# Score matmuls of the small levels by four quarters of 32 keys instead of two halves of 64

## The chip, the cores and the metric

One core of one Trainium2 chip. The metric is the time of one execution on the device in microseconds; each version is run several times, and the median is compared. Engines are named TensorE (PE in the rows; its weight loads are PEld), VectorE (DVE), ScalarE (ACT), GpSimd (POOL) and SyncE (SP).

## The reference

A gated linear attention over 4 batches, 8 heads, 768 positions and head size 48 feeds a weighted sum of 4 expert layers, and that feeds a product layer:

```python
f = 1.0 / (1.0 + np.exp(-f_logit))
for t in range(S):
    state = f[:, :, t, :, None] * state + k_t v_t^T     # per head, 48 x 48
    y[:, :, t] = q_t @ state
x = y as [B * S, H * D]                                  # 3072 x 384
out = sum_e p[:, e] * (relu(x @ w1[e]) @ w2[e])          # 4 experts, 384 -> 1024 -> 384
result = ((out @ m2w1) * (out @ m2w2)) @ m2w3 @ m2w_out  # 384 -> 1024 -> 1024 -> 384
```

All of it is float32.

## The kernel before

**Attention.** Heads go in pairs, 16 pairs in all (4 batches of 4). A pair's q, k and gates lie on 112 partitions (`ROWS`: the two heads at 0 to 47 and 64 to 111). The 768 positions are 6 chunks of 128. Inside a chunk the scores come level by level, `LEVELS` = 1, 2, 4, 8, 16, 32, 64: at a level of a size, positions are cut into blocks of that size, and the queries of each second block meet the keys of the block before it. So at level `size` a query needs only keys of its own group of 2 x `size` positions. For a level, TensorE (the `level` stage of `tensor_program`) makes keys x queries products for all 6 chunks into two PSUM banks, 3 chunks a bank; then VectorE scales q and k by the gates for the next level (lines 836 and 838) and takes out of the banks what the level's mask marks (`copy_predicated`, line 857, once a bank); GpSimd multiplies the gates at the block ends (line 995). The next level's matmuls wait for the scaled q and k (`qk_scaled`) and for their banks to be read (`selected`, in `wait_bank`).

Levels 1 to 32 go by two halves of 64 keys (line 578): a half of the keys is the stationary operand, 112 x 64, the moving one is the queries of that half's blocks, 2 heads x 32 = 64 columns, and the result goes to 64 partitions of the bank. That is 12 matmuls a level. In the trace each float32 matmul stands as two MATMUL records and two LDWEIGHTS records, so 24 of each. Level 64 takes whole chunks (line 569, 6 matmuls of 128 columns). After the levels come the transposed keys (line 589), the state update (600), the outputs y (616, 620) and the turn of y to the layout of the layers (628).

**Layers.** All large products go through `products` (lines 455 to 457): each float32 operand is split into a high and a low part, and three matmuls of 384 columns make one product. A step of an expert layer is 9 such matmuls of `first` into a `hps` bank, the ReLU split on ScalarE and VectorE (`h_low`, line 938), and 9 of `second` into `acc`.

**Order.** `schedule` writes one list of stages, and each engine runs its own part of it in this order. In the first stage (to about 127 us) the four pairs of batch 0 run, two at a time, with the preparation of the weights between them. In the second, each expert step of batch b carries one step of the attention of batch b + 1 behind its 18 matmuls: `qk_scale`, seven levels, `k_turn`, `update`, `y`. This happens for batches 1 to 3 (levels at 150 to 325, 490 to 665 and 830 to 1003 us); the last batch's layers run alone. In the first pair of each batch, `diag_step` also loads six chunks of q and k (`qn_sb`, `kn_sb`) through one buffer, GpSimd multiplies them (line 987) and VectorE sums them (line 811).

The weights are split by ScalarE (line 750) and GpSimd (line 1019).

Of the kernel before, what the change touches and what calls it, by code (L numbers as in the profile page):

```python
# [12 lines left out]
P = 128  # L13
LEVELS = [1, 2, 4, 8, 16, 32, 64]
NL = len(LEVELS)
HALF = P // 2
# [216 lines left out]
def build(nc, qT, kT, fT, q_nat, k_nat, v_nat, probs, w1, w2, m2w1, m2w2, w3T, w_out, masks_in, ident_in, own_head_in, outT):  # L233
# [5 lines left out]
    ROWS = 64 + D  # L239
# [19 lines left out]
    with ExitStack() as ctx:  # L259
# [49 lines left out]
        def slot_of(n):  # L309
            return n if n < 3 else (n - 3) % 2  # L310
# [143 lines left out]
        def products(eng, bank, l_hi, l_lo, r_hi, r_lo, start, stop):  # L454
            eng.matmul(bank, l_hi, r_hi, start=start, stop=False)  # L455
            eng.matmul(bank, l_hi, r_lo, start=False, stop=False)  # L456
            return eng.matmul(bank, l_lo, r_hi, start=False, stop=stop)  # L457
# [91 lines left out]
        def tensor_program(pe):  # L549
            for stage, args in plan:  # L550
                if stage == "level":
                    n, li = args
                    size, slot = LEVELS[li], slot_of(n)
                    QQK = slots[slot][0]
                    K = QQK[:, 2, :]
# [7 lines left out]
                    right = QQK[0:ROWS, 0:2, :].rearrange("p t (c m two i) -> p t c m two i", c=CH, two=2, i=size)  # L563
                    for c in range(CH):
                        j = c % HC
                        bank = bank_of["level", n, li, c // HC]
                        if size == HALF:
                            out = bank[:, j * P:(j + 1) * P].rearrange("p (t m i) -> p t m i", t=2, i=size)
                            mm = pe.matmul(out, K[0:ROWS, c * P:(c + 1) * P], right[:, :, c, :, 1, :], start=True, stop=True)
                            continue  # L570


                        blocks = HALF // size // 2
                        for half in range(2):
                            rows, ms = slice(half * HALF, (half + 1) * HALF), slice(half * blocks, (half + 1) * blocks)
                            out = bank[rows, j * P:(j + 1) * P].rearrange("p (t m i) -> p t m i", t=2, i=size)[:, :, ms, :]
                            keys = K[0:ROWS, c * P + half * HALF:c * P + (half + 1) * HALF]
                            mm = pe.matmul(out, keys, right[:, :, c, ms, 1, :], start=True, stop=True)  # L578
                    mm.then_inc(level_done.sem, 1)
                elif stage == "k_turn":  # L580
                    n, = args
                    K = slots[slot_of(n)][0][:, 2, :]
# [9 lines left out]
                elif stage == "update":  # L592
# [6 lines left out]
                    for c in range(CH - 1):  # L599
                        mm = pe.matmul(bank_of["update", n][0:ROWS, c * UD:(c + 1) * UD], kT_sb[n % 2][:, c, :],  # L600
                                       vy_sb[:, c, hp * UD:(hp + 1) * UD], start=True, stop=True)
                    mm.then_inc(update_done.sem, 1)
                elif stage == "y":
# [6 lines left out]
                    for t in range(2):  # L610
                        wait_bank(pe, ("y", n, t))
                        bank = bank_of["y", n, t]
                        for j in range(HC):
                            c = t * HC + j
                            if c:
                                pe.matmul(bank[:, j * UD:(j + 1) * UD], q_b[0:ROWS, c - 1, :], state[0:ROWS, c - 1, :],  # L616
                                          start=True, stop=False)
                            for a in range(2):
                                vc = slice((2 * hp + a) * D, (2 * hp + a + 1) * D)
                                mm = pe.matmul(bank[:, (2 * j + a) * D:(2 * j + a + 1) * D], sc[:, c, a, :], vy_sb[:, c, vc],  # L620
                                               start=c == 0, stop=c == 0 or a == 1)
# [9 lines left out]
                elif stage == "w34_product":  # L631
                    ft, part = args
# [6 lines left out]
                    for k in range(part * FT // 2, (part + 1) * FT // 2):  # L639
                        lc, rc = ft % 3 * F + k * P, k * DM  # L640
                        mm = products(pe, bank, w3_hi[:, lc:lc + P], w3_lo[:, lc:lc + P],
                                      wo_hi[:, rc:rc + DM], wo_lo[:, rc:rc + DM], k == 0, k == FT - 1)
                    if part:
                        mm.then_inc(w34_done.sem, 1)
                elif stage == "first":
                    t, = args
                    b, g, tb, ft = steps[t]
                    half, fl = divmod(ft, FH)
                    hi, lo = wr[half]
                    xh, xl, cols = (x_hi, x_lo, slice(tb * TB, (tb + 1) * TB)) if g < E else (x2_hi, x2_lo, slice(0, TB))  # L650
                    for which in range(1 if g < E else 2):
# [16 lines left out]
                        for k in range(KT):  # L668
                            if ft == 0 and g == 0:
                                pe.wait_ge(x_lo_made.sem, x_lo_made.at(b, k, tb))  # L670
                            if ft == 0 and g == E and which == 0:
                                pe.wait_ge(x2_lo_made.sem, x2_lo_made.at(b, tb, k))
                            wc = which * W_A + k * FH * P + fl * P
                            mm = products(pe, hps[bank_no][:, 0:TB], hi[:, wc:wc + P], lo[:, wc:wc + P],
                                          xh[:, k, cols], xl[:, k, cols], k == 0, k == KT - 1)
# [4 lines left out]
                elif stage == "second":  # L680
                    t, = args
                    b, g, tb, ft = steps[t]
                    half, fl = divmod(ft, FH)
# [4 lines left out]
                    for m in range(KT):  # L688
# [14 lines left out]
                        mm = products(pe, acc[m][:, 0:TB], w_hi, w_lo, hi[:, :], lo[:, :], ft == 0, ft == FT - 1)  # L703
# [342 lines left out]
        @block.tensor  # L1046
        def _(eng):
            tensor_program(eng)
# [28 lines left out]
```

## Time and profile before

| | us |
|---|---|
| median of 3 runs (1446.87 to 1448.59) | 1447.45 |
| the profiled execution | 1446.87 |
| its span, first to last instruction | 1445.0 |

The profiled execution is the fastest of the three; 1.87 us of it lie around the span. In the rows, "busy" is the union of an engine's instructions. A matmul record lasts from its start to a modelled end and overlaps the next ones, so what a row of matmuls costs is seen from start to start. Lines are those of the kernel before; in the changed kernel, lines below the edit stand one lower in the file (line 578 becomes 579).

### The profile page before, as it was taken

To read this page: it belongs to the slowest core of one execution; us is meant where nothing else is said; L and a number is where in the kernel's file an instruction comes from. 1 tells how busy PE (TensorE), PEld (TensorE's weight loads), DVE (VectorE), ACT (ScalarE), POOL (GpSimd) and SP (SyncE) were. 2 spreads that over 40 slices of the span, in tenths; PEclk is the share of its full clock that TensorE was granted. 3 is DMA by queue.
4 is the path that set the end of the run, shared out by engine and by line. 5 is a ranking of instruction groups with operands and counts; after the bars stand their busy time and mean duration, and the time that the engine had idled before them with its cause. 6 is when DMAs were issued, how large, how long until landed. Compare 5 with 4: busy or idle time off the path is not lost.

```text
span 1445.0 us, 23603 instructions
## 1 busy us (share of the span) xinstructions
PE 1369.8 (95%) x9880; PEld 1332.8 (92%) x9880; DVE 719.0 (50%) x1190; ACT 365.4 (25%) x662; POOL 496.4 (34%) x420
## 2 busy tenths in 40 slices
PE   3778899999999999999999999999999999999998
PEld 2778799989999899999999989998999999999998
DVE  8997765763333567665233377667223222222222
ACT  1112222212232312121333312121223223223321
POOL 3312433444340425262441243253523134234310
PEclk9999999999999999999999999999999999999999
DMA  7421623031120533130311252211212032123100
GB/s 192 127 72 45 202 67 102 25 100 41 59 88 17 173 91 93 32 114 11 99 44 44 72 184 69 80 45 56 72 49 66 18 115 84 38 76 99 44 1 33
DMA packets 68361, 109.80 MB, mean 76 GB/s; under 512 B 5152, under 2 KB 43168, under 8 KB 68256
## 3 DMA queue, kind: packets, MB, share of 16 engines
q1 hardware_dynamic: 68256, 108.30, 24.8%
q8 instruction: 78, 1.28, 0.4%
q14 instruction: 27, 0.22, 0.0%
HBM read 103.51 MB, written 4.77 MB: 75 GB/s over the span
## 4 chain that ended last, share of the span: by engine, by line
PE 76%; DVE 9%; DMA 5%; POOL 5%; issue 2%; SPq 2%; ACT 1%; POOLq 0%; DVEq 0%; ACTq 0%
PE hps L455 13%; PE hps L457 12%; PE hps L456 12%; PE acc L455 10%; PE acc L457 10%; PE acc L456 10%; DMA kn_sb<-k_nat 5%; PE ring L578 2%; PE ring L620 2%; DVE scores L857 2%; POOL w_half_lo L1019 2%; DVE qqk_sb L836 2%; PE ring L616 1%; POOL qn_sb L987 1%; DVE qqk_sb L838 1%
## 5 line engine op out<-in xcount | busy, mean ns | idle before, releaser
L1019 POOL TENSOR_TENSOR w_half_lo<-raw,w_half_hi 128x768 fp32r<-128x768 f32 x156 | 291.3, 1871 | 368.9 <-ACT w_half_hi L750 368.8
L455 PE MATMUL hps<-x_hi,w_half_hi 128*128 128x384 f32 x1152 | 401.0, 348 | 8.6 <-POOL w_half_lo L1019 3.2
L457 PE MATMUL hps<-x_hi,w_half_lo 128*128 128x384 f32 x1152 | 387.2, 336 | 0.0
L456 PE MATMUL hps<-x_lo,w_half_hi 128*128 128x384 f32 x1152 | 387.1, 336 | 0.0
L776 ACT ACTIVATE h_hi<-hps 128x384 fp32r<-128x384 f32 x256 | 126.0, 492 | 726.8 <-PE hps L457 726.8
L938 DVE SCALAR_TENSOR_TENSOR h_lo<-hps,h_hi 128x384 fp32r<-128x384 f32 x256 | 141.6, 555 | 242.3 <-ACT h_hi L776 242.3
L457 PE MATMUL acc<-h_hi,w_half_lo 128*128 128x384 f32 x768 | 257.1, 335 | 0.0
L455 PE MATMUL acc<-h_hi,w_half_hi 128*128 128x384 f32 x768 | 256.7, 334 | 0.0
L456 PE MATMUL acc<-h_lo,w_half_hi 128*128 128x384 f32 x768 | 256.7, 334 | 0.0
L455 PEld LDWEIGHTS hps<-x_hi,w_half_hi 128*128 128x128 f32 x1152 | 217.1, 188 | 17.5 <-issue 7.9
L456 PEld LDWEIGHTS hps<-x_lo,w_half_hi 128*128 128x128 f32 x1152 | 217.3, 189 | 0.0
L457 PEld LDWEIGHTS hps<-x_hi,w_half_lo 128*128 128x128 f32 x1152 | 217.1, 188 | 0.0
L836 DVE TENSOR_TENSOR qqk_sb<-qqk_sb,f_sb 112x768 f32<-112x768 f32 x105 | 124.3, 1184 | 62.7 <-PE ring L578 48.1
L455 PEld LDWEIGHTS acc<-h_hi,w_half_hi 128*128 128x128 f32 x768 | 144.4, 188 | 0.0
L457 PEld LDWEIGHTS acc<-h_hi,w_half_lo 128*128 128x128 f32 x768 | 144.3, 188 | 0.0
L456 PEld LDWEIGHTS acc<-h_lo,w_half_hi 128*128 128x128 f32 x768 | 144.3, 188 | 0.0
L932 DVE TENSOR_TENSOR h_f<-hps,a_sb 128x384 f32<-128x384 f32 x64 | 35.7, 557 | 196.2 <-PE hps L457 172.1
L750 ACT CAST w_half_hi<-raw 128x768 fp32r<-128x768 f32 x160 | 132.1, 828 | 0.7 <-DMA raw<-w 0.7
L857 DVE COPY_PREDICATED scores<-masks,ring 128x384 f32<-128x384 int32 x202 | 129.8, 703 | 0.0
L578 PEld LDWEIGHTS ring<-qqk_sb 112*64 112x64 f32 x2004 | 70.5, 144 | 64.1 <-issue 29.4
L1026 POOL TENSOR_TENSOR x_acc<-weighted,x_acc 128x384 f32<-128x384 f32 x72 | 78.9, 1125 | 134.1 <-DVE weighted L974 134.1
L578 PE MATMUL ring<-qqk_sb 112*64 112x64 f32 x2004 | 82.2, 233 | 43.6 <-DVE scores L857 23.1
(107 smaller groups left out, 1325.2 us busy)
## 6 DMA issues: line engine op xcount, KB each, us to landing
raw<-w SPq DMA_DIRECT2D x64, 768.0 KB, 4.5
raw<-m2w SPq DMA_DIRECT2D x16, 768.0 KB, 4.5
p_bc<-probs_dram SPq DMA_DIRECT2D x16, 384.0 KB, 3.7
vy_sb<-v_nat SPq DMA_DIRECT2D x4, 1152.0 KB, 10.7
qn_sb<-q_nat SPq DMA_DIRECT2D x24, 192.0 KB, 2.4
kn_sb<-k_nat SPq DMA_DIRECT2D x24, 192.0 KB, 2.6
outT<-x_acc SPq DMA_DIRECT2D x8, 576.0 KB, 3.2
f_sb<-fT SPq DMA_DIRECT2D x30, 144.0 KB, 3.1
```

Source lines behind the costliest of these rows:

```text
L455: eng.matmul(bank, l_hi, r_hi, start=start, stop=False)
L456: eng.matmul(bank, l_hi, r_lo, start=False, stop=False)
L457: return eng.matmul(bank, l_lo, r_hi, start=False, stop=stop)
L578: mm = pe.matmul(out, keys, right[:, :, c, ms, 1, :], start=True, stop=True)
L750: act.copy(wr[half][0][:, cols], raw[:, cols]).then_inc(w_hi_made.sem, 1)
L776: act.activation(h_hi[:, :], hps[t % 2][:, 0:TB], ACT.Relu).then_inc(h_hi_made.sem, 1)
L836: dve.tensor_tensor(v[:, 0:2, :, 1, :], v[:, 0:2, :, 1, :], left.unsqueeze(1).to_broadcast([ROWS, 2, m, hb]), ALU.mult)
L857: dve.copy_predicated(out, mask, data).then_inc(selected.sem, 1)
L932: dve.tensor_tensor(hf, hps[1][:, 0:TB], a, ALU.mult).then_inc(ab_done.sem, 1)
L938: dve.scalar_tensor_tensor(lo[:, :], hps[t % 2][:, 0:TB], 0.0, hi[:, :].bitcast(F32), ALU.max, ALU.subtract).then_inc(h_lo_made.sem, 1)
L1019: pool.tensor_tensor(lo[:, cols], raw[:, cols], hi[:, cols].bitcast(F32), ALU.subtract).then_inc(w_lo_made.sem, 1)
L1026: pool.tensor_tensor(xa, weighted[:, m, :], xa, ALU.add).then_inc(summed.sem, 1)
```

## The change

At levels 1, 2, 4, 8 and 16 a chunk goes by four quarters of 32 keys. A quarter's stationary operand is 112 x 32, its moving operand 2 x 16 = 32 columns, and its result goes to 32 partitions of the bank; `tile_position` names the column of the array at which the quarter begins. Level 32 stays at two halves, level 64 at whole chunks.

```diff
@@ -570,12 +570,13 @@
                             continue
 
 
-                        blocks = HALF // size // 2
-                        for half in range(2):
-                            rows, ms = slice(half * HALF, (half + 1) * HALF), slice(half * blocks, (half + 1) * blocks)
+                        parts = 2 if size == 32 else 4
+                        width, blocks = P // parts, HALF // size // parts
+                        for part in range(parts):
+                            rows, ms = slice(part * width, (part + 1) * width), slice(part * blocks, (part + 1) * blocks)
                             out = bank[rows, j * P:(j + 1) * P].rearrange("p (t m i) -> p t m i", t=2, i=size)[:, :, ms, :]
-                            keys = K[0:ROWS, c * P + half * HALF:c * P + (half + 1) * HALF]
-                            mm = pe.matmul(out, keys, right[:, :, c, ms, 1, :], start=True, stop=True)
+                            keys = K[0:ROWS, c * P + part * width:c * P + (part + 1) * width]
+                            mm = pe.matmul(out, keys, right[:, :, c, ms, 1, :], start=True, stop=True, tile_position=(0, part * width))
                     mm.then_inc(level_done.sem, 1)
                 elif stage == "k_turn":
                     n, = args
```

Nothing is moved to another place. TensorE's list before, at a level of the second stage (`acc` and `hps` are banks of the layers, `ring` of the attention, `qqk_sb` holds q and k; a count stands behind a row that repeats):

```order
L456 MATMUL acc<-h_lo,w_half_hi 128x384
L457 MATMUL acc<-h_hi,w_half_lo 128x384
L578 MATMUL ring<-qqk_sb 64x2x32 x12
L455 MATMUL hps<-x_hi,w_half_hi 128x384
L456 MATMUL hps<-x_lo,w_half_hi 128x384
```

and in the changed kernel:

```order
L456 MATMUL acc<-h_lo,w_half_hi 128x384
L457 MATMUL acc<-h_hi,w_half_lo 128x384
L579 MATMUL ring<-qqk_sb 32x2x16 x24
L455 MATMUL hps<-x_hi,w_half_hi 128x384
L456 MATMUL hps<-x_lo,w_half_hi 128x384
```

Twice as many matmuls stand in the same place, each with half the keys and half the queries; the columns that stream through the array for a chunk are 2 x 64 before and 4 x 32 after. 80 levels (16 pairs x 5) change, 960 matmuls come in addition. Waits and semaphores are the same.

## Rows read from the trace of the kernel before

**Rows 1.** The page, busy time by engine, and the chain's shares by engine.

```profile
PE 1369.8 (95%) x9880; PEld 1332.8 (92%) x9880; DVE 719.0 (50%) x1190; ACT 365.4 (25%) x662; POOL 496.4 (34%) x420
...
PE 76%; DVE 9%; DMA 5%; POOL 5%; issue 2%; SPq 2%; ACT 1%; POOLq 0%; DVEq 0%; ACTq 0%
```

**Rows 2.** Windows by stage: window, its length, each engine's busy time, PEclk, DMA.

```profile
16.00:127.00 111.00, 83.15 (x900) 77.00 (x897) 102.99 (x159) 18.67 (x29) 29.01 (x41) 0.97 0.42 117
127.00:1001.00 874.00, 846.10 (x6388) 817.14 (x6388) 480.46 (x784) 220.14 (x402) 325.23 (x280) 1.00 0.26 79
1001.00:1445.00 444.00, 438.20 (x2567) 436.43 (x2563) 124.12 (x234) 124.23 (x228) 135.77 (x91) 1.00 0.18 57
```

**Rows 3.** Timeline of TensorE around one level of the second stage: start, us, instruction, count.

```profile
158.17 0.34 PE L457 MATMUL acc<-h_hi,w_half_lo 128*128 128x384 f32 x1
158.44 0.92 PE L578 MATMUL ring<-qqk_sb 112*64 112x64 f32 x24
159.29 0.44 PE L455 MATMUL hps<-x_hi,w_half_hi 128*128 128x384 f32 x1
159.57 0.34 PE L456 MATMUL hps<-x_lo,w_half_hi 128*128 128x384 f32 x1
159.75 0.35 PE L457 MATMUL hps<-x_hi,w_half_lo 128*128 128x384 f32 x1
```

**Rows 4.** Line 578 in that level (min/median/max ns), and its first two records.

```profile
L578 PE MATMUL ring<-qqk_sb x24: 218/220/273, 158.4 to 159.1; 112*64 112x64 f32 x24
...
158.44 0.28 PE L578 MATMUL ring<-qqk_sb 112*64 112x64 f32 x2
```

**Rows 5.** Other float32 matmuls: a size-64 level, two of 48 columns, their durations.

```profile
229.37 1.50 PE L569 MATMUL ring<-qqk_sb 112*128 112x128 f32 x12
...
193.97 0.32 PE L620 MATMUL ring<-vy_sb,scores 128*128 128x48 f32 x2
...
L620 PE MATMUL ring<-vy_sb,scores x2: 203/238/273, 194.0 to 194.0; 128*128 128x48 f32 x2
```

**Rows 6.** TensorE's sequencer: the waits ahead of and behind one level's 12 matmuls.

```profile
L444 PEldq EVENT_SEMAPHORE  x1: 51/51/51, 304.8 to 304.8; - x1
...
L667 PEldq EVENT_SEMAPHORE  x1: 51/51/51, 305.1 to 305.1; - x1
...
304.92 0.48 PE L578 MATMUL ring<-qqk_sb 112*64 112x64 f32 x9 [0.85 <-DVE scores L857]
```

**Rows 7.** The chain that ended last, 127 to 335 us: start, us, what.

```profile
150.69 12.26 DMA kn_sb<-k_nat
...
204.20 0.87 PE ring L578 x24
205.10 1.51 DVE qqk_sb L836
...
208.73 0.59 DVE h_lo L938
...
212.75 0.85 PE ring L578 x24
...
225.33 0.85 PE ring L578 x24
229.53 1.34 PE ring L569 x12
...
264.87 0.92 PE ring L578 x24
...
296.38 4.53 POOL x_acc L1026 x3
300.91 4.63 POOL w_half_lo L1019 x2
...
323.41 0.85 PE ring L578 x24
```

**Rows 8.** The chain's shares by line, 127 to 1001 us.

```profile
by line: PE hps L455 12.2%; PE hps L457 11.0%; PE hps L456 11.0%; PE acc L457 8.9%; PE acc L456 8.9%; PE acc L455 8.9%; DMA kn_sb<-k_nat 7.4%; PE ring L578 3.8%; PE ring L620 3.1%; POOL w_half_lo L1019 2.9%; DVE qqk_sb L836 2.1%; DVE scores
```

**Rows 9.** The chain, 0 to 127 us: pieces of line 578.

```profile
53.58 0.57 PE hps L578 x12
54.14 0.35 PE ring L578 x12
...
116.07 0.57 PE hps L578 x12
116.64 0.35 PE ring L578 x12
```

**Rows 10.** Windows of two level steps, as rows 2.

```profile
208.20:212.50 4.30, 4.19 (x44) 3.86 (x42) 4.30 (x6) 1.22 (x2) 2.35 (x2) 1.00 0.26 47
216.70:220.90 4.20, 4.20 (x44) 3.85 (x42) 3.37 (x6) 1.21 (x2) 2.21 (x3) 1.00 0.25 48
```

## The prediction

> **What bounds the kernel now.** I read the page first: TensorE is busy 95% of the span, and the chain that ended last runs on TensorE for 76% of it [rows 1]. So time taken off TensorE counts, but only where the chain runs through it. The stages differ [rows 2]. From 16 to 127 us VectorE is busy 102.99 of 111 us and TensorE 83.15: there VectorE is the bound. From 127 to 1001 us, where 60 of the 80 changed levels lie, TensorE is busy 846 of 874 us. After 1001 us no level runs, and nothing changes.
>
> The timeline of one level [rows 3] gives its price on a full TensorE. Two products of a layer lie 0.17 to 0.18 us apart. From the last product ahead of the level (158.17) to the second behind it (159.57) are 1.40 us, which would be 0.35 without the level: it costs 1.05 us. Of that 0.92 us are the 24 records themselves; what is lost when the array goes over to the halves and back stands as 0.27 us ahead of the level (158.17 to 158.44) and 0.28 behind (159.29 to 159.57), in place of 0.17 each.
>
> Inside the level the reader should see that the two halves already run side by side. One record lasts 0.22 us [rows 4], so 24 starts fill 0.92 - 0.22 = 0.70 us, some 0.059 us for each two. The first two records together last 0.28 us and the longest of the level 0.273 [rows 4]: they start within 0.01 us. A whole-array matmul of 128 columns needs (1.50 - 0.275) / 11 = 0.111 us from start to start [rows 5], that is two cycles a column at 2.4 GHz (0.107; the granted clock stands at 1.00 there [rows 2]) and 0.005. By the same reckoning 64 columns need 0.053 us, and 0.006 are left over. So the 0.059 us hold two records that stream together, each at the array's pace. That is the measured fact on which the change rests: halves do not take turns.
>
> **The change, part by part.** *The stream of a level.* 24 records in twos become 48 in fours, of 32 columns and 32 weight columns each. If four quarters run side by side as two halves do, a four needs 2 x 32 / 2.4 = 0.027 us of streaming and the same 0.006: 0.033 us. 12 fours make 0.40 us in place of 0.70, a gain of **0.30 us a level**. No row shows four quarters, nor a record of 32 columns. The bounds: at best the leftover shrinks to what the 48-column record has. That one follows the record before it by 0.32 - 0.273 = 0.047 us (0.04 to 0.05 by the rounding) against 0.040 of streaming [rows 5]; with 0.002 over, a four takes 0.029 us and the gain is 0.35. The shortest step between records of one column group that the trace shows is this 0.047; a four that could not go under 0.042 would leave 0.50 us a level and a gain of 0.20. The page TensorEngine Tiling (Array Packing) of the Trainium skill, in Available Configurations, has a mode of four tiles of 128 rows by 32 columns; no run here has shown it yet.
>
> *Issue.* 960 more matmuls are 1,920 more MATMUL records and as many weight loads. At the level at 304.92 us the sequencer passed the wait ahead of it at 304.8 and stood at the wait behind all 48 of its instructions at 305.1 [rows 6]: 0.3 us for 48, some 6 ns each (4 to 8 by the rounding), while the array worked until 304.92 + 0.92 = 305.84. The changed level has 96, so 0.4 to 0.8 us, 0.6 in the middle. Where TensorE is full this runs ahead under the products, so the array decides. Only at a level that TensorE has waited for could issue hold the stream at 0.6 us instead of 0.40; the chain has few of these (264.87 with its 0.92 is one [rows 7]). If issue set the pace everywhere at 0.58, the gain would be 0.12; that is my lower bound. I take 0.30, since it comes from the rows nearest to the case, the halves of the same line.
>
> *Change of mode, waits, semaphores.* As many as before, 0.1 us in and out as now; nothing added or removed. PSUM writes go to the same banks, and VectorE reads them as before.
>
> *How many levels lie on the chain.* Between 127 and 335 us the chain has 13 pieces of 24 records of line 578, from 204.20 to 323.41 [rows 7]. Three of them (225.33, 323.41 and the one between) are the last ahead of a level of 64 (229.53), so they are of size 32 and do not change: **10 of 20** count. Over the whole second stage the line holds 3.8% of 874 us [rows 8], 33.2 us; at 0.85 us a piece that is 39, so the other two batches have 13 each too: 30 levels. In the first stage the chain has four pieces of line 578; those at 53.58 and 116.07 [rows 9] are of size 16, the other two of size 32: 2 more. **32 x 0.30 = 9.6 us.**
>
> *The other 48, at nothing.* 18 lie in the first stage under VectorE's 102.99 us. In each batch, 5 lie in the first pair, where the chain is the load, multiply and sum of q and k through one buffer (from 150.69 [rows 7], six chunks, to 184 us): a shorter level only waits longer. 3 lie in the fourth pair under GpSimd (296.38 and 300.91, 9.2 us in a row), and 1 each in the second and third pair under VectorE (205.10 to 208.73). If that cover were gone, they would add at most 48 x 0.30 = 14 us; I see nothing that removes it. Where the gain stands, VectorE has to keep up: a step now takes 4.2 us, of which VectorE works 3.37 at the size-8 level [rows 10]; in a step of 3.9 it still has 0.5 us free. At the size-2 level it works 4.30 of 4.30; that step is already counted at nothing, but what VectorE is late there can eat part of the next level's gain.
>
> **Sum.** 1446.87 - 9.6 = 1437.3 us for the profiled execution; that one lies 0.6 under the median of its three runs, so the median goes to 1447.45 - 9.6 = **1437.9 us**. With 0.12 to 0.35 us a level the likeliest case spans 3.8 to 11.2 us, 1436.2 to 1443.6. A move of 0.2%, 2.9 us, is about what can be told from none.
>
> **The rivals.**
>
> *1. No gain at the array (0.19).* A record may not get shorter below some column count, four quarters may go two at a time, or issue may need 0.06 us for a four. For it: no record in the trace is under 48 columns, and that one has 0.047 us. At 0.05 + 0.006 a four takes 0.056 and the gain is 0.03 us x 32 = 1.0 us, 1446.5. Two at a time, 24 twos at 0.033 take 0.79 us: 0.09 x 32 = 2.9 us slower, 1450.3. Against it: the halves start within 0.01 us of each other, and the 48-column record is near its 0.040 of streaming. Beside this stands the Trainium skill, TensorEngine Tiling (Array Packing), section Instruction Overhead: a matmul has about 60 cycles of overhead on trn2, free size 1 takes as long as 60, and one should not take the tiling factor from a dimension that is small already. The change does just that, 64 columns to 32. By that rule a 32-column record would cost what one of 60 columns does, and by this estimate next to nothing would be gained; the 48-column row, at 0.047 us, does not settle it.
>
> *2. The quarters take turns (0.11), slower.* If four column groups cannot be fed at once, 48 records of 0.027 + 0.002 us go one behind the other: 1.39 us a level, 0.69 more than now. On 32 levels that is 22 us, 1469.5; levels now under VectorE come onto the chain as well, 45 of them give 31 us, 1478.5. It decides once a four takes over 0.066 us (0.79 us a level: +2.9 us). Against it: the halves show no such limit; for it: nothing shows that twice the streams can be read from the same tile.
>
> *3. The gain is given back to VectorE (0.05).* If of the 10 levels a batch the 4 next to a full VectorE step give nothing, 20 levels are left: 6.0 us, 1441.5.
>
> **How the numbers follow.** The forecast has 0.65. Faster by over 0.2%: the forecast, rival 3 and nothing of rival 1, 0.70. Within 0.2%: most of rival 1, 0.17. Slower: rival 2 and the two-at-a-time end of rival 1, 0.13. Range: the forecast's span with a little below, 1435.5, up to 1448.5 to take in rival 3 and the part of rival 1 that stays near the time of before: 0.65 + 0.05 + some 0.12 hold 0.8.
>
> **What the profile of the changed kernel would show.** A level of 48 records should stand on a timeline as some 0.62 us (0.40 of starts and a last record of 0.22), four of them starting within about 0.03 us, and the two products around it should be 1.1 us apart where they are 1.40 now. The chain should have the same ten levels a batch, each 0.3 us shorter, and the steps with VectorE at 3.37 us should take 3.9. Wrong: a level of 0.9 us (rival 1) or 1.6 us (rival 2); or short levels with new waits of TensorE for `scores` or `h_lo` behind them (rival 3). The first pair of each batch should take as long as now; if it gets shorter too, my count of 32 is too low.

## The result

| | median, us | runs | ratio to before, 95% interval |
|---|---|---|---|
| before | 1447.45 | 5, 1445.15 to 1449.74 | |
| after | 1441.26 | 5, 1437.92 to 1442.36 | 0.9946 [0.9931, 0.9961] |
| after, a second time (before beside it: 1446.95) | 1440.24 | 5, 1438.58 to 1441.70 | 0.9952 [0.9939, 0.9964] |

The changed kernel is 6.2 us faster by the medians (6.7 the second time), 0.5%; by the intervals 5.6 to 10.0 us (5.2 to 8.8). Forecast were 9.6 us, 1437.9, with a range from 1435.5 to 1448.5. The profiled execution of after is the fastest of its five (1437.92); its span is 8.9 us under that of before, so it overstates the median.

The page of after: the span, busy time by engine, the chain's shares, to be set beside [rows 1]:

```profile
span 1436.1 us, 27443 instructions
...
PE 1351.6 (94%) x11800; PEld 1315.8 (92%) x11800; DVE 722.5 (50%) x1190; ACT 365.1 (25%) x662; POOL 495.8 (35%) x420
...
PE 76%; DVE 9%; DMA 5%; POOL 4%; issue 2%; SPq 1%; ACT 1%; POOLq 0%; DVEq 0%; ACTq 0%
```

TensorE is busy 18.2 us less, with 1,920 more records on each of its two lines. Windows of the stages, in the columns of [rows 2] (the last ends with the span, at 1436):

```profile
16.00:127.00 111.00, 77.77 (x1315) 72.52 (x1316) 102.30 (x158) 18.58 (x29) 29.17 (x40) 0.94 0.42 118
127.00:1001.00 874.00, 842.77 (x7900) 814.19 (x7900) 490.52 (x796) 221.16 (x405) 325.25 (x283) 0.99 0.26 79
1001.00:1436.00 435.00, 429.29 (x2494) 427.61 (x2492) 117.84 (x223) 123.06 (x226) 135.07 (x89) 1.00 0.18 58
```

From 16 to 127 us TensorE is busy 77.77 us instead of 83.15, and VectorE, which sets the pace there, 102.30 instead of 102.99. The mean granted clock of TensorE there is 0.94 instead of 0.97. Both windows end at 127 us, so they cannot show whether the stage became shorter; the `k_turn` times below can.

The same level as in [rows 3], timeline of TensorE:

```profile
157.97 0.34 PE L457 MATMUL acc<-h_hi,w_half_lo 128*128 128x384 f32 x1
158.23 0.63 PE L579 MATMUL ring<-qqk_sb 112*32 112x32 f32 x48
158.79 0.44 PE L455 MATMUL hps<-x_hi,w_half_hi 128*128 128x384 f32 x1
159.07 0.34 PE L456 MATMUL hps<-x_lo,w_half_hi 128*128 128x384 f32 x1
```

and line 579 in it (min/median/max ns), with the first four records of the level:

```profile
L579 PE MATMUL ring<-qqk_sb x48: 192/196/217, 158.2 to 158.7; 112*32 112x32 f32 x48
```

```profile
158.23 0.24 PE L579 MATMUL ring<-qqk_sb 112*32 112x32 f32 x4
```

From 157.97 to 159.07 are 1.10 us; it was 1.40, and 1.10 was forecast. The 48 records take 0.63 us, of which 0.20 is the last one's own length: 0.43 us for 47 starts, 0.009 us each, 0.037 us for each four (forecast 0.033). The first four together last 0.24 us where one lasts 0.217, so all four start within some 0.02 us. Four quarters do run side by side. It is the same at a level that TensorE had waited for:

```profile
263.73 0.62 PE L579 MATMUL ring<-qqk_sb 112*32 112x32 f32 x48 [0.75 <-DVE scores L858]
```

What stands ahead of the level and behind it stayed, 0.26 and 0.28 us. The prediction put what these have above 0.17 us down to the change of mode. But around the level of 64 of [rows 5], which takes the whole array, the same steps are 0.18 us (229.19 to 229.37) and 0.26 (230.63 to 230.89); so most of what stands behind is there without a change of mode too.

**Where the gain is found and where it is not.** A good ruler is the start of the `k_turn` transposes of each pair (line 589, after: 590), which the timeline gives. The step from one to the next covers one pair; each number is the mean over batches 1 to 3, which differ by at most 0.08 us, save for the second pair of e5 (0.26):

| step that ends with pair | before | after | gain | quarters with e5's order | halves with e6's order | gain |
|---|---|---|---|---|---|---|
| second of a batch | 48.23 | 47.37 | 0.86 | 46.35 | 47.53 | 1.18 |
| third | 47.99 | 47.05 | 0.94 | 46.77 | 47.96 | 1.19 |
| fourth | 50.10 | 49.50 | 0.60 | 48.89 | 49.78 | 0.89 |
| sum | | | 2.40 | | | 3.26 |

The forecast had ten levels a batch, 3.0 us. 2.40 / 0.29 = 8 levels pay. Three batches make 7.2 us; the rest of the difference to 6.2 lies in what precedes them and in what varies from run to run. The last `k_turn` of batch 0 came at 131.1 us before, 131.4 after, and in later runs at 133.3 (after) and 134.5 (halves there, as before): over the ten profiles of this document it came at 130.5 to 134.5. The first stage varies by that much from run to run, and shows no gain.

**What TensorE waits for instead.** Waits of TensorE from 127 to 1001 us, before (who waited for whom, us in total, times, longest):

```profile
PE ring L578 <- DVE scores L857: 14.0, 15, 2.7
...
PE hps L455 <- DVE h_lo L938: 2.9, 11, 0.3
```

and after:

```profile
PE ring L579 <- DVE scores L858: 13.4, 16, 1.6
PE hps L455 <- DVE h_lo L939: 8.0, 19, 0.6
```

The wait for the banks (`scores`) is about as long as before. The one that grew is that of the first product of a layer step for `h_lo`, the low part that VectorE makes of the hidden layer: 2.9 us in 11 waits became 8.0 in 19. The chain of after, from 205 to 268 us, in the form of [rows 7], shows two places:

```profile
205.10 1.81 DVE qqk_sb L837
...
209.01 0.60 DVE h_lo L939
209.65 0.44 PE hps L455
...
255.20 0.58 PE ring L579 x42
...
260.82 0.98 DVE qqk_sb L837
261.81 1.29 DVE qqk_sb L839
263.10 0.96 DVE scores L858 x2
264.06 0.45 DVE h_lo L939
264.56 0.44 PE hps L455
...
267.95 0.56 PE ring L579 x42
```

In the third pair, the level of size 8 stood on the chain before (264.87 in [rows 7]). It stands there no more: now the chain goes from VectorE's gates (260.82, 261.81) through both copies (263.10) and `h_lo` (264.06) to the products on TensorE (264.56); the level of 263.73, shorter by 0.29 us, only made the products wait for `h_lo`. In the second pair the chain from 205.10 runs through `h_lo` (209.01) as it did in [rows 7], and its first piece takes 1.81 us where it took 1.51. That is what the level ahead of it had gained, given back. At this place after runs 0.3 us late (its `k_turn` of the pair before came at 185.91, that of before at 185.65), and its level ended 0.3 us sooner in the pair's own time, hence 205.10 in both. GpSimd's weight split, before and after,

```profile
203.96 1.83 POOL L1019 TENSOR_TENSOR w_half_lo<-raw,w_half_hi 128x768 fp32r<-128x768 f32 x1 [5.34 <-ACT w_half_hi L750]
```

```profile
204.26 1.84 POOL L1020 TENSOR_TENSOR w_half_lo<-raw,w_half_hi 128x768 fp32r<-128x768 f32 x1 [5.35 <-ACT w_half_hi L751]
```

ended at 205.79 and 206.10, and in both kernels VectorE's line 836 (837), begun under it, ended 0.8 us after it (206.61 and 206.91). So of ten levels a batch two are covered now: one by GpSimd's piece with VectorE under it, one by `h_lo`.

The starts of the levels on the timeline confirm it level by level. In the third pair levels 1 to 32 start at 251.79, 255.99, 260.19, 264.87, 269.04 and 273.24 us before, at 251.25, 255.13, 259.02, 263.73, 267.88 and 271.77 after. By how much the step from the start of a level to the start of the next became shorter, in us, median of batches 1 to 3 (e6 and e5 are the experiments below in which VectorE's order is changed):

| pair, kernels compared | level 1 | 2 | 4 | 8 | 16 |
|---|---|---|---|---|---|
| second, before and after | 0.15 | -0.15 | 0.23 | 0.29 | 0.31 |
| third | 0.31 | 0.31 | -0.03 | 0.02 | 0.31 |
| fourth | 0.00 | 0.01 | 0.00 | 0.29 | 0.31 |
| second, e6 (halves) and e5 (quarters) | 0.15 | 0.20 | 0.30 | 0.29 | 0.31 |
| third | 0.31 | 0.31 | -0.04 | 0.27 | 0.31 |
| fourth | 0.00 | 0.00 | 0.30 | 0.29 | 0.31 |

The ten levels that the forecast counted on the chain are 1, 4, 8 and 16 of the second pair, 1, 2, 8 and 16 of the third, 8 and 16 of the fourth. Eight of them pay; level 1 of the second pair (its 0.15 us is gone again at level 2) and level 8 of the third do not.

The step of [rows 10] that was to leave VectorE 0.5 us of 3.9, in after:

```profile
216.95:220.83 3.88, 3.88 (x67) 3.59 (x66) 3.60 (x6) 1.22 (x2) 2.23 (x3) 1.00 0.22 36
```

It has the length that was forecast, but VectorE works 3.60 us in it instead of 3.37: its line 837 begins earlier under GpSimd's piece and lasts longer for it.

### The profile page after: what moved, and what is told of

It is laid out like the page before. It is cut to its first block, busy times and chain, and to the rows that moved or that the text cites. A ratio compares the mean times of both kernels' runs of the same rounds, so it can differ in the third digit from the quotient of the medians.

```text
span 1436.1 us, 27443 instructions
## 1 busy us (share of the span) xinstructions
PE 1351.6 (94%) x11800; PEld 1315.8 (92%) x11800; DVE 722.5 (50%) x1190; ACT 365.1 (25%) x662; POOL 495.8 (35%) x420
## 4 chain that ended last, share of the span: by engine, by line
PE 76%; DVE 9%; DMA 5%; POOL 4%; issue 2%; SPq 1%; ACT 1%; POOLq 0%; DVEq 0%; ACTq 0%
PE hps L455 13%; PE hps L457 12%; PE hps L456 12%; PE acc L455 10%; PE acc L457 10%; PE acc L456 10%; DMA kn_sb<-k_nat 4%; DVE scores L858 3%; PE ring L621 2%; POOL w_half_lo L1020 2%; DVE qqk_sb L837 2%; PE ring L579 2%; PE ring L617 1%; DVE qqk_sb L839 1%; POOL qn_sb L988 1%
## 5 line engine op out<-in xcount | busy, mean ns | idle before, releaser
L837 DVE TENSOR_TENSOR qqk_sb<-qqk_sb,f_sb 112x768 f32<-112x768 f32 x105 | 129.1, 1230 | 50.4 <-PE ring L579 35.9
L996 POOL TENSOR_TENSOR f_sb<-f_sb 112x384 f32<-112x384 f32 (+6 forms) x105 | 47.5, 453 | 188.7 <-DVE qqk_sb L839 188.7
L579 PEld LDWEIGHTS ring<-qqk_sb 112*32 112x32 f32 (+1 forms) x3684 | 50.1, 117 | 65.8 <-issue 29.5
## 6 DMA issues: line engine op xcount, KB each, us to landing
qn_sb<-q_nat SPq DMA_DIRECT2D x24, 192.0 KB, 2.4
kn_sb<-k_nat SPq DMA_DIRECT2D x24, 192.0 KB, 2.6
```

The lines of the kernel that those rows point to most:

```text
L837: dve.tensor_tensor(v[:, 0:2, :, 1, :], v[:, 0:2, :, 1, :], left.unsqueeze(1).to_broadcast([ROWS, 2, m, hb]), ALU.mult)
L996: pool.tensor_tensor(ends[:, :, 1], ends[:, :, 0], ends[:, :, 1], ALU.mult).then_inc(f_product.sem, 1)
```

## The experiments

**e1: the changed kernel again**, on the same chip as e2 to e4.

> The changed kernel once more, beside the three others on the same chip. Its profiled execution had a span 8.9 us shorter than before, its median only 6.2. If the profiled one is an ordinary execution, this run again lies 6 to 9 us under the kernel before, in the same steps: about 0.8 us for each second pair of a batch, 0.9 for each third, 0.6 for each fourth. If the 8.9 us hold a lucky first pair of batch 2 (1.6 us there), this span is 7 to 8 us shorter.

Measured 1440.24 us, ratio 0.9952 [0.9939, 0.9964], profiled span 1439.9, 5.1 us under before. The three steady steps of a batch gave 0.8, 0.9 and 0.6 us again; the first pair of batch 2 gave 1.3 us once more, while batch 3's first pair lost 1.5. The span is 5.1 us shorter where 6 to 9, or 7 to 8 with a lucky first pair, were expected: that first pair and a first stage 2.2 us later than before (133.3 against 131.1) took it. So the steady part is sure, and first pairs and the first stage vary by 1 to 2 us from run to run.

**e2 and e3: one stage alone.** One line is changed in each (the comments are added here):

```diff
-                        parts = 2 if size == 32 else 4
+                        parts = 4 if size < 32 and n >= PAIRS else 2     # e2: batches 1 to 3
+                        parts = 4 if size < 32 and n < PAIRS else 2      # e3: batch 0
```

> Quarters only in batches 1 to 3, halves in batch 0. Theory: the whole gain comes in the second stage, and the first stage, where VectorE is the bound, gives some of it back through more time at the lower clock (the changed kernel is 0.3 us later than before at the second pair of batch 1, and its clock mean is 0.989 where it was 0.995). Then this is as fast as the changed kernel or up to 1.5 us faster, and its clock is near 0.993 or above. Rival: the first stage brings its own 0.6 to 1 us and the clock is chance; then this is about 1 us slower than the changed kernel and its clock is 0.989 too.

> Quarters only in batch 0, halves in the others. Theory: no gain, within 1 us of the kernel before or up to 1 us slower, with a lower clock mean than before in the stretch up to 160 us. Rival: 0.6 to 1 us faster than before.

e2: 1441.98 us, 0.9959 [0.9945, 0.9974]. e3: 1447.57 us, 1.0003 [0.9994, 1.0011]. Quarters in batch 0 bring nothing that can be measured, and the gain comes in the second stage, all of it as far as these runs can tell; my two levels of the first stage (0.6 us) were not found. But e2 did not come out as its theory said: it should have been as fast as e1 or faster, with a clock near 0.993. By the medians it is 1.7 us slower, which the intervals do not tell from none, and the clock of its six runs is 0.987 to 0.991, no higher than that of after (0.989 to 0.990). Over the stretch that contains the first stage the clock does differ. Windows from 16 to 160 us, columns as in [rows 2], of before, after, e3 and e2:

```profile
16.00:160.00 144.00, 108.24 (x1084) 100.41 (x1081) 122.84 (x189) 29.14 (x48) 40.49 (x50) 0.95 0.43 120
```

```profile
16.00:160.00 144.00, 104.02 (x1553) 97.13 (x1554) 122.86 (x188) 29.17 (x48) 40.48 (x49) 0.92 0.43 122
```

```profile
16.00:160.00 144.00, 104.69 (x1503) 97.65 (x1504) 121.36 (x188) 29.14 (x48) 39.53 (x49) 0.92 0.43 120
```

```profile
16.00:160.00 144.00, 105.94 (x1073) 98.71 (x1072) 121.66 (x187) 27.87 (x47) 38.05 (x49) 0.94 0.40 111
```

The mean granted clock of that stretch is 0.91 to 0.92 in the four profiles with all the change's quarters in batch 0 (after, e1, e3, e5; TensorE busy 103.5 to 104.7 us) and 0.93 to 0.95 in the three with halves there (before, e2, e6; 105.9 to 110.9 us). In e4 below, where the quarters keep TensorE busy 116.8 us of this stretch, it is 0.95. So TensorE, with less to do in a stage where VectorE sets the pace, spends more time at 1.2 GHz. Whether this took away the 0.6 us or whether they were never there, e3 does not tell: its interval is 2.5 us wide. That stays open.

**e4: the quarters in turn.** The edit against the kernel before (cut; the rest makes the quarters as the change does):

```diff
-                    for c in range(CH):
+                    parts = 1 if size == HALF else 2 if size == 32 else 4
+                    order = [(c, part) for part in range(parts) for c in range(CH)] if parts == 4 else [(c, part) for c in range(CH) for part in range(parts)]
+                    for c, part in order:
...
```

> The same quarters in another order: a level goes through all six chunks with the first quarter, then with the second and so on, so that neighbouring matmuls share a column group and cannot stream side by side. Theory: a level's 48 records start one behind the other, 0.03 us apart, 1.4 us in all where they take 0.43 now; on 32 to 45 levels of the chain that is 31 to 45 us more than the changed kernel, 1472 to 1486. Rival: the gain comes from the smaller operands and not from four going at once; then this is as fast as the changed kernel.

Measured 1468.58 us, 1.0148 [1.0133, 1.0162]. The timeline of a level:

```profile
206.41 0.34 PE L457 MATMUL acc<-h_hi,w_half_lo 128*128 128x384 f32 x1
206.68 1.41 PE L577 MATMUL ring<-qqk_sb 112*32 112x32 f32 x48
208.03 0.44 PE L455 MATMUL hps<-x_hi,w_half_hi 128*128 128x384 f32 x1
208.30 0.34 PE L456 MATMUL hps<-x_lo,w_half_hi 128*128 128x384 f32 x1
```

The same 48 records take 1.41 us instead of 0.63, (1.41 - 0.19) / 47 = 0.026 us from start to start in the mean. Inside one column group they are further apart. The first eight of the level,

```profile
206.68 0.44 PE L577 MATMUL ring<-qqk_sb 112*32 112x32 f32 x8
```

make (0.44 - 0.20) / 7 = 0.034 us, and the median of the 47 steps is 0.031; nine steps, around the three changes from one column group to the next, are under 0.007, as where groups alternate. From 206.41 to 208.30 are 1.89 us, where it is 1.10 with the quarters interleaved: 0.79 more, and 28.3 us over e1 are 36 such levels. The 1472 to 1486 expected were too high, since 0.03 us from start to start had been taken for the whole level. The rival that the smaller operands bring the gain is out: without neighbours on other column groups the change would be a loss of 21.6 us. It is at once the price of rival 2 of the prediction, which I had put at 22 to 31 us.

**e5 and e6: VectorE's order.** In batches 1 to 3 the second copy of a level waits until the next `h_lo` is made, or the next level, `update`, `y` or `turn` begins; e5 is this on the changed kernel, e6 on the kernel before.

```diff
+            late = []
+
+            def select_late():
+                while late:
+                    dve.copy_predicated(*late.pop(0)).then_inc(selected.sem, 1)
+
             for stage, args in plan:
+                if stage in ("level", "update", "y", "turn"):
+                    select_late()
...
+                        if n >= PAIRS and t == 1:
+                            late.append((out, mask, data))
+                            continue
                         dve.copy_predicated(out, mask, data).then_inc(selected.sem, 1)
...
                 elif stage == "h_low":
...
+                    select_late()
```

> The changed kernel, with one thing moved on VectorE in batches 1 to 3: a level's second copy out of the banks is done after the next low part of the hidden layer (line 939 of the changed kernel) instead of ahead of it. Theory: of ten levels a batch two bring nothing, because TensorE now waits for that low part behind VectorE's copies (19 waits, 8.0 us in the second stage, where before there were 11 and 2.9). With the low part ahead, these waits fall under 2 us and the time lies 4 to 7 us under the changed kernel. Rival: the missing levels are lost to the first stage and to chance in the first pairs; then the waits move elsewhere and the time is that of the changed kernel, within 1 us.

> The same move on VectorE in the kernel before, with halves. Theory: only 2.9 us of such waits stand there, so it gains 1 to 3 us on the kernel before, and the quarters are worth 8 to 10 us on top of it (e5 against e6) where they are worth 6.5 without the move. Rival: the move is worth the same with halves as with quarters.

e5: **1434.97 us, 0.9914 [0.9901, 0.9927]**. e6: 1444.54 us, 0.9985 [0.9976, 0.9994]. Each against the kernel before that ran beside it (1447.11 here), the move alone is worth 2.6 us with halves and 5.4 to 6.0 with quarters; the quarters on top of it are worth 9.6 us (1444.54 - 1434.97) where they were worth 6.2 to 6.7 without. All three lie where they were expected, and the rival, that the move is worth the same with halves, is out. TensorE's waits of the second stage (127 to 1005 us) in e5, its longest kinds,

```profile
PE ring L579 <- DVE scores L869: 19.8, 17, 3.3
PE ring L579 <- DVE qqk_sb L829: 3.1, 3, 2.8
PE hps L455 <- issue: 2.2, 1, 2.2
PE hps L455 <- POOL w_half_lo L1032: 1.4, 4, 0.5
```

and in e6:

```profile
PE ring L578 <- DVE scores L868: 13.5, 12, 2.9
PE ring L578 <- DVE qqk_sb L828: 3.0, 3, 2.7
PE hps L455 <- issue: 2.2, 1, 2.2
PE hps L455 <- POOL w_half_lo L1031: 1.4, 4, 0.5
```

The wait for `h_lo` is gone from both. In e5 the wait for `scores` has grown from 13.4 to 19.8 us; half of that lies in the first pairs, and most of the rest ahead of level 4 of the fourth pair, 1.6 us instead of 0.95. The rival of e5 expected just that, but also an unchanged time. VectorE in e5 at the place of 264.06 above, with `h_lo` (line 950) between the two copies (869 and 801):

```profile
262.88 0.55 DVE L869 COPY_PREDICATED scores<-masks,ring 128x384 f32<-128x384 int32 x1
263.34 0.55 DVE L950 SCALAR_TENSOR_TENSOR h_lo<-hps,h_hi 128x384 fp32r<-128x384 f32 x1
263.81 0.56 DVE L801 COPY_PREDICATED scores<-masks,ring 128x384 f32<-128x384 int32 x1
```

The steps of a batch (the table above) are 3.26 us shorter with quarters than with halves: 3.26 / 0.29 = 11 levels pay instead of 8. By the table of levels above these are the two that were missing (level 8 of the third pair, and levels 1 and 2 of the second, which bring 0.35 together) and level 4 of the fourth pair, which the forecast had not counted. So the missing levels were lost behind VectorE's order, and not in the first stage. GpSimd's piece lies over VectorE's instruction in the second pair of e5 too, so by itself it does not cover a level.

**e7 and e8: which levels pay.** Again one line in each, with comments added:

```diff
-                        parts = 2 if size == 32 else 4
+                        parts = 4 if size < 4 else 2              # e7: levels 1 and 2
+                        parts = 4 if 4 <= size < 32 else 2        # e8: levels 4, 8 and 16
```

> Quarters at levels 1 and 2 only, halves at 4 to 32. By the chain, with the two levels a batch taken out that turned out to be covered, 2 levels a batch are left, 6 in all: 6 x 0.29 = 1.7 us under the kernel before. By my first count (3 a batch) 2.6 us.

> Quarters at levels 4, 8 and 16 only. By the chain, 6 levels a batch, 18 in all: 18 x 0.29 = 5.2 us under the kernel before, nearly all that the changed kernel gains. By my first count (7 a batch and two in the first stage) 6.6 us. Rival, that every level pays alike: three fifths of the changed kernel's gain, 4 us.

e7: 1446.49 us, 1.0001 [0.9991, 1.0012]. e8: 1440.67 us, 0.9960 [0.9948, 0.9972]. By these ratios levels 4, 8 and 16 bring 5.8 us (4.1 to 7.5), where 5.2 were expected from the chain, and levels 1 and 2 at most 1.3, where 1.7 were expected; the twelve runs of e7 spread over 8.7 us. The timelines are sharper. In e7 the steps of levels 1 and 2 of the third pair are 0.29 us shorter each, and over the levels of the other two pairs nothing is gained: 0.6 us a batch, the two levels that the chain had. In e8 levels 8 and 16 of the second and fourth pair and level 16 of the third gain 0.27 to 0.29 us each, 1.4 us a batch, and level 4 of the second pair nothing. So levels 1 and 2 are not worthless: they bring about a quarter of the 2.4 us a batch, and e7's run times do not resolve it. VectorE's two copies are longer at these levels (1.9 us for both, 1.0 at the larger ones), but that alone does not cover a level: in the third pair both pay in full.

## Why the prediction held, and where it was off

The time, 1441.26 us, is 3.4 above the forecast's 1437.9 and next to the 1441.5 of rival 3, which had a chance of 0.05. The range held it because it reached over 13 us. The likeliest span (1436.2 to 1443.6) held it as well, but it was drawn for levels worth less than 0.30 us each, not for fewer of them: there the number came out by luck.

- **The stream of a level** was right: 0.037 us for four against 0.033, 0.29 us a level against 0.30. The leftover on top of the streaming did not quite stay: it is 0.010 us, where 0.006 had been carried over from the halves.
- **Issue** did not hold a level at 0.6 us of starts, not even the one of 263.73 that TensorE had waited for: its starts take 0.62 - 0.20 = 0.42 us. Whether issue has a part in the leftover of 0.010 us is not shown.
- **The number of levels on the chain** was the step that was mis-sized: "10 of 20 count" a batch, and eight paid. I took the chain of before as fixed and checked VectorE only by its free time in a step: 3.37 of 4.2 us in [rows 10], which was to leave 0.5 us of a step of 3.9. VectorE works 3.60 us in that step now. And what TensorE needs from VectorE in a step comes at a place in VectorE's order, behind the gates and two copies: with TensorE 0.29 us earlier, the next product arrived ahead of `h_lo`. That this order is the cause is shown by e5 and e6, which change nothing else. Rival 3 named the giver (VectorE) with 4 of 10 levels lost, and the sign by which it was to be known, new waits for `h_lo`, came (2.9 to 8.0 us); it was 2 of 10, one of them behind a GpSimd piece under which VectorE's instruction did not finish earlier. By 24 levels the sum is 24 x 0.29 = 7.0 us, and 6.2 and 6.7 were measured.
- **The first stage**: 2 levels counted, none found; but 0.6 us lies inside e3's interval.
- **The cover of the other levels** held in the second to fourth pair: none of those five pays in after. For one the reason was wrong: level 4 of the fourth pair was put under GpSimd, but its step falls by 0.32 us when the copy alone moves behind `h_lo` (e6), and by 0.30 more with quarters (e5). For the first pairs it is not settled. From the last `k_turn` of a batch to the first of the next are 192.7 and 192.0 us before, 191.2 and 191.6 after, 191.4 and 193.5 in e1.
- **Rival 1** (no gain for few columns): out. By the Trainium skill, TensorEngine Tiling (Array Packing), Instruction Overhead, a matmul of one column takes as long as one of 60. The trace differs where column groups alternate: records of 32 columns start every 0.009 us. Within one column group (e4) they are 0.031 us apart in the median, the two cycles a column of the prediction's rows (0.027 us) and 0.004; 32 columns at two cycles are 64 cycles, more than 60, so no run here shows whether such a floor lies below. **Rival 2** (turns): the halves' rows spoke against it rightly; e4 shows what it would have cost.

What is not settled: the price of the lower clock in the first stage, whether the first pairs gain, and what makes the leftover of 0.010 us for four quarters.

## What to carry to other kernels

Small matmuls whose results go to different column groups should be issued interleaved, a group after the other; going from groups of 64 to groups of 32 took 0.29 us from a burst of 0.92, and how far this goes for other widths is not shown here. The same matmuls in another order took nearly three times as long from first start to last, and a timeline of one burst shows it. A gain counted on the chain holds only until the next engine's order ends it: for each place look not at the other engine's free time, but at when the result that TensorE needs next is made in that engine's list, and what stands ahead of it. Here moving one copy behind one short instruction was worth nearly as much again as the change itself.

## What the runs showed of the hardware

- Four column groups of 32 at 112 rows, float32, with weight loads between: 0.037 us for four matmul records of 32 columns, against 0.059 for two of 64 and 0.111 for one of 128.
- In one column group, records of 32 columns follow each other at 0.031 us in the median (e4), two cycles a column at 2.4 GHz (0.027) and 0.004 more. The mean over e4's level is 0.026, because records overlap at the changes of group.
- A VectorE instruction on 112 x 768 float32 that begins under a GpSimd weight split of 128 x 768 ends 0.81 to 0.82 us after GpSimd's instruction, whenever it began: so in 352 of 354 cases from 140 us on in the ten profiles. (The other two began within 0.05 us of GpSimd's end and ended 0.91 after it.) Without a GpSimd instruction beside it, it lasts 0.93 to 1.00 us. Begun earlier, it only lasts longer: 1.51 and 1.81 us in the two chains above.
